# Hash sums of an attention kernel: two planes in one weight block, sums joined by two engines

## What was changed

For pairs i = 2 to 7 (`SPLIT_SUMS = 2`) the sums of queries and keys are made apart. GpSimd builds once, for each side, a weight block with 64 columns of the high plane and 64 columns of the low plane. A side's sums are four matmuls: the block with the high part, then with the low part of the queries or keys. 64 rows of the result hold the sums with the high plane, 64 those with the low plane. ScalarE copies the low rows out of PSUM into `q_raw`, VectorE adds the high rows to them there, and when both sides are there VectorE makes the bits in one more instruction. The query sums take a place of their own in the ring, in the first third of the step, the key sums at its end. GpSimd prepares the queries ahead of the keys for these pairs. The raw hash planes move into a part of `rec_wide`.

```diff
+        SPLIT_SUMS = 2
...
         for u in range(STEPS):
-            ring += [(v, j) for v, j in ((u + 1, 2), (u + 2, 0), (u + 2, 1)) if v < STEPS]
+            tiles = [(v, j) for v, j in ((u + 1, 2), (u + 2, 0), (u + 2, 1)) if v < STEPS]
             if u % 4 == 0 and u // 4 + 1 < PAIRS:
-                ring.append(("bits", u // 4 + 1))
+                if u // 4 + 1 >= SPLIT_SUMS:
+                    tiles.insert(1, ("q bits", u // 4 + 1))
+                tiles.append(("bits", u // 4 + 1))
+            ring += tiles
...
+            def join_planes():
+
+                gp.wait_ge(plane_hi_done, 1)
+                gp.wait_ge(plane_lo_done, 1)
+                for side in range(2):
+                    here, other = (slice(64 * half, 64 * half + 64) for half in (side, 1 - side))
+                    for part, columns in ((plane_hi, here), (plane_lo, other)):
+                        gp.tensor_scalar(plane_both[side][:, columns], f32(part[:, side, here]), 1.0, 1.0,
+                                         ALU.mult, ALU.mult).then_inc(planes_joined, 1)
...
+            def copy_low_sums(i, side):
+
+                name = ("q bits", "bits")[side]
+                r = place[name, i]
+                act.wait_ge(slot_full, r + 1)
+                act.activation(halves(bit_sum[64 * side:64 * side + 64, :]), slot_rows(r, 1 - side),
+                               ACT.Copy).then_inc(low_sums_copied, 1)
...
                 turned_hi(u, 2)
                 turned_hi(u, 3)
+                if ("q bits", u // 4 + 1) in place and u % 4 == 0:
+                    copy_low_sums(u // 4 + 1, 0)
                 if u + 1 < STEPS:
                     exp_tile(u + 1, 2)
...
                 if u + 2 < STEPS:
                     exp_tile(u + 2, 0)
+                if ("q bits", u // 4 + 1) in place and u % 4 == 0:
+                    copy_low_sums(u // 4 + 1, 1)
...
+            def add_sums(i, side):
+
+                r = place[("q bits", "bits")[side], i]
+                rows = slice(64 * side, 64 * side + 64)
+                dve.wait_ge(slot_full, r + 1)
+                dve.wait_ge(low_sums_copied, 2 * (i - SPLIT_SUMS) + side + 1)
+                dve.tensor_tensor(halves(bit_sum[rows, :]), slot_rows(r, side), halves(bit_sum[rows, :]),
+                                  ALU.add).then_inc(slot_taken, 1)
+
+            def split_bits(i):
+
+                dve.wait_ge(slot_taken, place["bits", i] + 1)
+                for s in range(2):
+                    dve.wait_ge(masks_in[s], MASKS * i)
+                dve.tensor_scalar(bits[:], bit_sum[:], bit_low[:, 0:1], bit_size[:, 0:1], ALU.is_gt,
+                                  ALU.mult).then_inc(bits_done, 1)
...
                 turned_lo(u, 2)
                 turned_lo(u, 3)
+                if ("q bits", u // 4 + 1) in place and u % 4 == 0:
+                    add_sums(u // 4 + 1, 0)
...
-                if ("bits", u // 4 + 1) in place and u % 4 == 0:
+                if ("q bits", u // 4 + 1) in place and u % 4 == 0:
+                    add_sums(u // 4 + 1, 1)
+                    split_bits(u // 4 + 1)
+                elif ("bits", u // 4 + 1) in place and u % 4 == 0:
                     bucket_bits(u // 4 + 1)
...
+            def joined_sums(i, side):
+
+                r = place[("q bits", "bits")[side], i]
+                pe.wait_ge(slot_taken, slot_free(r))
+                parts = ((q_hi, q_rounded), (q_lo, q_prepared)) if side == 0 else ((k_hi, k_rounded), (k_lo, k_prepared))
+                for m, (source, ready) in enumerate(parts):
+                    pe.wait_ge(ready, i + 1)
+                    for c in range(2):
+                        mm = pe.matmul(slot(r)[:, c, :], plane_both[side][:], source[:, c * HQ:(c + 1) * HQ],
+                                       start=(m == 0), stop=(m == 1))
+                mm.then_inc(slot_full, 1)
...
                 if u + 1 < STEPS:
                     scores(u + 1, 2)
+                if ("q bits", u // 4 + 1) in place and u % 4 == 0:
+                    if u // 4 + 1 == SPLIT_SUMS:
+                        pe.wait_ge(planes_joined, 4)
+                    joined_sums(u // 4 + 1, 0)
                 turn(u, 2)
                 turn(u, 3)
...
-                if ("bits", u // 4 + 1) in place and u % 4 == 0:
+                if ("q bits", u // 4 + 1) in place and u % 4 == 0:
+                    joined_sums(u // 4 + 1, 1)
+                elif ("bits", u // 4 + 1) in place and u % 4 == 0:
                     bit_sums(u // 4 + 1)
```

More of the change, by code:

```diff
@@ L148, in build @@
             rec_wide = sb("rec_wide", [P, S], F32, att)
-            plane = sb("plane", [P, 8, 32], F32, att)
             plane_hi = sb("plane_hi", [P, 2, P], F32R, att)
             plane_lo = sb("plane_lo", [P, 2, P], F32R, att)
+            plane_both = [sb(f"plane_both{side}", [P, P], F32R, att) for side in range(2)]
             proj_raw = sb("proj_raw", [P, P], F32, att)
-            plane_sign = rec_wide[:, 0:2 * P].rearrange("p (a c) -> p a c", a=8)
+            plane_sign, plane = (rec_wide[:, 2 * P * n:2 * P * (n + 1)].rearrange("p (a c) -> p a c", a=8) for n in range(2))
+            bit_sum = q_raw
         wb_hi = sb("wb_hi", [P, FB // 2 * 2 * DM], F32R)
@@ L289, in slot_free, with slot_rows @@
             return 0 if r < 2 or r == THIRD else 2 if r == THIRD + 2 else r - 1
+        def slot_rows(r, half):
+            return slot(r)[64 * half:64 * half + 64]
         def turned(m):
@@ L313, in build @@
         plane_lo_done = sem("plane_lo_done")
+        planes_joined = sem("planes_joined")
+        low_sums_copied = sem("low_sums_copied")
+        bits_done = sem("bits_done")
         low_step = sem("low_step")
@@ L447, in move_masks @@
             def move_masks(i, s):
-                sp.wait_ge(slot_taken, place["bits", i] + 1)
+                if i < SPLIT_SUMS:
+                    sp.wait_ge(slot_taken, place["bits", i] + 1)
+                else:
+                    sp.wait_ge(bits_done, i - SPLIT_SUMS + 1)
                 for dst, side in ((q_lomask, 0), (k_himask, 1)):
@@ L685, in prepare_qk, with round_k, round_q, low_k @@
                     gp.wait_ge(ops_in[s], MOVES * i)
+                if i < SPLIT_SUMS:
+                    round_k(i)
+                    round_q(i)
+                    low_k(i)
+                    low_q(i)
+                else:
+                    round_q(i)
+                    low_q(i)
+                    round_k(i)
+                    low_k(i)
+            def round_k(i):
                 gp.wait_ge(k_in, 16 * (i + 1))
                 gp.tensor_scalar(k_hi[:], k_raw[:], 1.0, 1.0, ALU.mult, ALU.mult).then_inc(k_rounded, 1)
+            def round_q(i):
                 gp.wait_ge(q_in, 16 * (i + 1))
                 gp.tensor_scalar(q_hi[:], q_raw[:], -SCALE, 1.0, ALU.mult, ALU.mult).then_inc(q_rounded, 1)
+            def low_k(i):
                 gp.wait_ge(k_rounded, i + 1)
                 gp.tensor_tensor(k_lo[:], k_raw[:], f32(k_hi[:]), ALU.subtract).then_inc(k_prepared, 1)
+            def low_q(i):
                 gp.wait_ge(q_rounded, i + 1)
@@ L730, in _ @@
             prepare_v(0)
+            join_planes()
             prepare_qk(1)
```

## The program it belongs to

```python
q_bits = (np.einsum('bhsd,dk->bhsk', q, proj) > 0).astype(np.int64)
k_bits = (np.einsum('bhsd,dk->bhsk', k, proj) > 0).astype(np.int64)
powers = 2 ** np.arange(n_bits)
q_bucket = np.sum(q_bits * powers, axis=-1)
k_bucket = np.sum(k_bits * powers, axis=-1)
mask = q_bucket[:, :, :, None] == k_bucket[:, :, None, :]
scores = scale * np.matmul(q, k.transpose(0, 1, 3, 2))
scores = np.where(mask, scores, -1000000000.0)
scores = scores - np.max(scores, axis=-1, keepdims=True)
attn = np.exp(scores)
attn = attn / (np.sum(attn, axis=-1, keepdims=True) + 1e-09)
return np.matmul(attn, v).astype(np.float32)
```

## Where the time went without the edit

| what | value |
|---|---|
| time, median of 3 runs | 882.74 us (882.01 to 882.83) |
| the profiled execution's own time | 881.37 us |
| its span | 879.6 us |
| TensorE matmul busy | 870.3 us (99%) |
| VectorE busy | 498.6 us (57%) |
| ScalarE busy | 328.0 us (37%) |
| GpSimd busy | 530.8 us (60%) |
| four steps of the attention (77.40 to 104.90 us): TensorE | 27.50 of 27.50 us |
| the same stretch: VectorE, ScalarE, GpSimd | 24.28, 22.89, 19.40 us |
| granted TensorE clock there | 1.00 |

### One profiled run, no edit

The page is one execution under the profiler, slowest core; times in us unless marked ns, Lnnn a source line. Parts: engine busy times, 40 slices in busy tenths (PEclk is TensorE's granted clock), DMA queues, the critical chain, the costliest instruction groups (busy, mean ns, idle before and its releaser), DMA issues. The chain is left out here.

```text
span 879.6 us, 14368 instructions
## 1 busy us (share of the span) xinstructions
PE 870.3 (99%) x5055; PEld 779.3 (89%) x5055; DVE 498.6 (57%) x991; ACT 328.0 (37%) x744; POOL 530.8 (60%) x653
## 2 busy tenths in 40 slices
PE   8999999999999999999999999999999999999998
PEld 7999999999888888899999999999999998878886
DVE  7988898889667841323233423243323333977763
ACT  6888888888411111111122122111111221333332
POOL 7478664563597439952049982079952289897700
PEclk9999999999999999999999999999999999999999
DMA  6786667854349863164043164051362333000001
GB/s 199 188 216 183 165 180 211 199 128 95 95 152 330 282 247 112 61 228 168 13 168 98 57 229 180 16 200 62 133 233 90 120 96 132 13 16 22 25 24 48
DMA packets 54878, 119.08 MB, mean 135 GB/s; under 512 B 7088, under 2 KB 28208, under 8 KB 52248
## 3 DMA queue, kind: packets, MB, share of 16 engines
q1 hardware_dynamic: 48424, 74.52, 28.9%
q10 hardware_dynamic: 6384, 43.65, 13.6%
HBM read 76.12 MB, written 18.51 MB: 108 GB/s over the span
## 5 line engine op out<-in xcount | busy, mean ns | idle before, releaser
L1105 ACT ACTIVATE g_hi<-c_even 128x512 fp32r<-128x512 f32 x36 | 22.8, 633 | 240.4 <-DVE c_even L1368 240.4
L1228 DVE TENSOR_SCALAR_CACHE_REDUCE masked<-bank 128x768 f32<-128x768 f32 x96 | 91.6, 956 | 13.8 <-PE bank L1564 7.4
L1235 DVE TENSOR_TENSOR pt_lo<-bank,pt_hi 128x384 fp32r<-128x384 f32 x192 | 97.5, 549 | 2.5 <-ACT pt_hi L992 2.4
L992 ACT ACTIVATE pt_hi<-bank 128x384 fp32r<-128x384 f32 x192 | 84.2, 491 | 26.7 <-PE bank L1575 26.6
L983 ACT ACTIVATE prob<-masked,row_min 128x768 f32<-128x768 f32 x96 | 90.2, 939 | 9.1 <-issue 5.4
L1362 DVE TENSOR_TENSOR c_odd<-bank,c_odd 128x256 f32<-128x256 f32 x36 | 15.3, 425 | 126.6 <-PE bank L1668 126.6
L766 POOL TENSOR_SCALAR wa_hi<-w_raw 128x512 fp32r<-128x512 f32 (+1 forms) x32 | 19.8, 619 | 106.2 <-PE bank L1668 80.5
L1575 PE MATMUL bank<-ident,prob 128*128 128x128 f32 x576 | 79.1, 272 | 0.9 <-ACT prob L983 0.4
L1647 PE MATMUL bank<-g_hi,wa_hi 128*128 128x512 f32 x192 | 75.2, 391 | 0.0
L1647 PE MATMUL bank<-g_hi,wb_hi 128*128 128x512 f32 x192 | 75.2, 391 | 0.0
L1648 PE MATMUL bank<-g_lo,wb_hi 128*128 128x512 f32 x192 | 75.1, 391 | 0.0
(11 more groups left out here) (304 smaller groups left out, 2573.8 us busy)
## 6 DMA issues: line engine op xcount, KB each, us to landing
x_all<-x_rows ACTq DMA_DIRECT2D x9, 2560.0 KB, 8.6
w_raw<-weights_in SPq DMA_DIRECT2D x72, 256.0 KB, 2.9
q_hihi<-q_hi SPq DMA_DIRECT2D x30, 192.0 KB, 4.0
x_all<-x_rows ACTq DMA_DIRECT2D x5, 1024.0 KB, 10.7
x_rows<-x_all SPq DMA_DIRECT2D x18, 256.0 KB, 4.2
w_raw<-weights_in SPq DMA_DIRECT2D x8, 512.0 KB, 6.7
t_rows<-form_tail SPq DMA_DIRECT2D x8, 512.0 KB, 5.1
form_tail<-x_rows ACTq DMA_DIRECT2D x4, 1024.0 KB, 11.3
```

The source lines that it names most:

```text
L992: act.activation(pt_hi[:, m % PT, :], turned(m), ACT.Copy).then_inc(pt_hi_done, 1)
L1228: dve.tensor_scalar(halves(masked[k % 3][:]), slot(r), CLAMP, None, ALU.min, ALU.min, accum_out=row_min[:, k % 3:k % 3 + 1]).then_inc(slot ...
L1235: dve.tensor_tensor(pt_lo[:, m % PT, :], turned(m), f32(pt_hi[:, m % PT, :]), ALU.subtract).then_inc(pt_lo_done, 1)
```

## Measured

Slower: a run takes 1.5% more time than it did.

| | before | after |
|---|---|---|
| time, median | 882.38 us (881.29 to 882.83, 4 runs) | 895.68 us (894.96 to 896.39, 4 runs) |
| ratio, with its 95% interval | | 1.015 (1.0138 to 1.0163) |
| span of the profiled execution | 879.6 us | 894.4 us |
| attention, from the start of the first to the start of the last product of the low parts with the values | 19.9 to 230.2, 210.3 us | 19.8 to 243.8, 224.0 us |
| from one pair's query sums to the next one's, mean of five | 27.35 us | 29.50 us |

The changed kernel is 13.3 us slower. The attention is 13.7 us longer in the traces (224.0 - 210.3). The two traced executions differ by 14.8 us (879.6, 894.4); the 1.1 us left over are no more than the spread of the executions (881.29 to 882.83, 894.96 to 896.39), so no loss is shown in the stages behind the attention. A pair costs 2.15 us more.

A forecast was written before the change was run, and what follows sets the result against it. TensorE was taken to set the attention's pace, busy all 27.50 us of a pair. Per pair -0.69 + 0.8 + 0.9 = +1.0 us, times six +6 us, gave 888.5 us, range 884.3 to 892.

The forecast's parts named there:

- What TensorE saves: Hash sums on TensorE: eight matmuls take 1.39 us in place of 2.08 for twelve, giving back 0.69 us per pair.
- The query sums: ScalarE's 768-column copy joins the chain emptying the value sums' bank; TensorE stands for nearly all of about 0.8 us.
- The key sums: Copy, addition and SBUF threshold precede VectorE's first subtraction, 1.3 to 1.8 us later; TensorE stands 0.7 to 1.2 us.
- VectorE: In the key sums' chain only: addition about 0.95 us and threshold from SBUF 0.5 to 1.0 us before the first subtraction.
- GpSimd: Its new order has q_lo ready just about when the query sums want it, and adds nothing in the sum.
- The idle time: ScalarE's and VectorE's idle time, some 3 to 4 us a pair, into which the copies might slip.
- the strongest way to the other side: Copies slip into idle time without holding a bank; only the 4.1 us gain remains: 878.6 us; faster by over 0.2%: 0.08.

## Review

### Why the prediction was right in direction and too small

The main cause of the 13.3 us: the hash sums now go through ScalarE and VectorE at points where TensorE waits for those two in order, once for the bank of the value sums and once for a bank of transposed blocks. By TensorE's own waits in the changed kernel a pair loses 0.97 us at the first, 1.58 us on the average at the second and 0.28 us one third later, and saves 0.70 us of matmuls: +2.1 us, where 2.15 (29.50 - 27.35) were measured. Without ScalarE's two copies the kernel took 886.1 in place of 895.7 us; with VectorE's work as before as well, pairs that had no other long wait took 26.67 to 26.95 us against 27.92.

- **What TensorE saves** was forecast as 0.69 us a pair. With eight matmuls and nothing else changed, a pair took 26.65 in place of 27.35 us in the trace, so the term is right there. The median of that run fell by 2.2 us and not by the 4.1 of six pairs (879.9 against 882.1, executions from 877.3 to 882.3), and why is open.
- **The query sums** were forecast to cost 0.8 us: ScalarE's copy of 768 columns goes ahead of the copy that empties the bank of the value sums. TensorE's wait there went from 0.17 to 1.14 us, and leaving that copy out gave 1.0 us a pair, 5.9 us in all. Right, and slightly small.
- **The key sums** were forecast at 0.7 to 1.2 us, 0.9 in the sum, and this is the term that was mis-sized: 1.46 to 1.75 us of wait over the six pairs, and 0.28 us more in the next third, which the sum did not have. The durations in it were about right (copy 0.80, addition 0.96, threshold out of SBUF 0.68 us). The step that failed counted the copy from the moment the sums are full, which takes ScalarE to be free then. It was not. In the pair whose query sums start at 102.99 its copy started at 110.47 with the sums full at about 109.8, since an exponential ran from 109.42, itself behind the issue of two transfers that ended at 109.03. What made ScalarE late is that TensorE comes to the transposes earlier relative to it, with 0.69 us of sums at the end of the step where 2.08 us used to let ScalarE and VectorE catch up: before, that exponential began 1.9 to 2.2 us ahead of the transposes in the six pairs; after, 0.2 to 0.5 us. ScalarE's copy on the query side has next to no part in it: with that copy left out the exponential began 0.2 to 0.6 us ahead, and the wait at the key sums was 1.34 to 1.75 us. With the key copy put ahead of the exponential and nothing else changed, ScalarE was free as the forecast had assumed: the wait was 1.1 us in all six pairs, inside the forecast 0.7 to 1.2, and the attention 2.8 us shorter.
- **VectorE** had in the prediction only its part in that chain. On its own, without any copy, its two additions and the threshold still made a pair 1.0 to 1.3 us longer than the threshold out of PSUM did (27.92 against 26.67 to 26.95). The query side then showed no wait longer than before; the loss stood at the key sums. There VectorE began 0.68 us after the start of the transposes and had an addition and a threshold to do, where before it began after 0.20 us with a threshold alone. The addition on the query side is 0.2 us of that at most: with it cut to two columns VectorE began after 0.50 us. In three of the six pairs the threshold also ran beside GpSimd, and took 1.09 to 1.17 in place of 0.68 us.
- **GpSimd** was said to add nothing, and in the changed kernel this is nearly so: `q_lo` ends at 102.94, the matmul that takes it starts at 103.34, and one pair of six shows 0.28 us. It was a narrow thing, though. With neither copy and VectorE's work as before, TensorE stood 1.35 and 2.12 us for it in two pairs. There GpSimd itself began late, 10.7 and 11.5 us after the first of the transfers that it waits for, against 8.7 to 8.8 in five of the changed kernel's pairs, while TensorE came at the same distance as always (12.4 to 12.5 us). Moving the query sums two thirds of a step ahead has thus a price that the other waits hid: these transfers now stand on TensorE's path.
- **The idle time** in the strongest way to the other side was put at 3 to 4 us a pair; by the rows it was 3.2 us on VectorE and 4.6 on ScalarE. No term hangs on it.

Taken out one after another, the parts give the same total: -0.70 (eight matmuls), +1.6 (the two copies, 29.50 - 27.92), +1.1 (VectorE, 27.92 less 26.83, the mean of the three intervals without a long wait), +0.2 left over (26.83 - 26.65), together +2.2 us, and times six 13 us, where +1.0 and 6 us were forecast. How much falls to the copies and how much to VectorE depends on the order in which they are taken out, since both stand in one chain. What most of the 0.2 us are stays open, and so does a schedule that keeps all of the work and still gains; none was tried.

### What to carry to other kernels

When work is moved off the engine that sets the pace, price it at the place in the receiver's order where it lands: follow what the paced engine waits for next (a bank, a slot) and ask how late the receiver already is at that moment, after the change. A block that is shortened on the pacing engine was also the others' time to catch up, so the same change takes slack from them while it adds work. And when a releaser in the trace ended within about 0.2 us of another candidate, look for a run in which the named one ended after the instruction that is said to have waited for it, or take one of the two away.

### What the runs showed of the hardware

- A threshold of 128 x 768 out of SBUF took 0.68 us, out of PSUM 1.08 us. The Trainium skill, "VectorE: DVE Perf Modes", section "Why PSUM operands drop a tier", says that a PSUM operand shuts out the mode in which VectorE uses both of its SBUF read ports; the two durations agree.
- That SBUF form pays for it beside GpSimd: 1.09 to 1.17 us for the same instruction with GpSimd at work, and up to 1.27 us for two columns that alone took 0.29. The PSUM form stayed at 1.07 us with GpSimd at work (105.34 to 106.41 with VectorE's work as before, GpSimd in `wa_lo` from 104.47 and `wa_hi` from 105.73).
- Half the partitions saved nothing. In the changed kernel's trace a copy between SBUF tiles on ScalarE took 0.83 to 0.85 us for 64 x 768 and 0.85 us for 128 x 768. On VectorE an addition of 64 x 768 with one input from PSUM took 0.96 us, a subtraction of 128 x 768 with both inputs from SBUF 0.95 us.
- With neither copy and VectorE's work as before, TensorE had a pause of 2.1 us for `q_lo`, and then ran at half the clock (columns: span, its length, busy time of PE, PEld, DVE, ACT and POOL with the instructions, granted clock, DMA share, GB/s):
```profile
126.00:128.70 2.70, 0.58 (x4) 0.26 (x3) 0.98 (x3) 0.23 (x2) 2.62 (x3) 0.96 0.54 149
128.70:130.00 1.30, 1.30 (x5) 1.21 (x6) 0.00 (x0) 0.00 (x0) 1.22 (x2) 0.50 0.00 0
130.00:132.00 2.00, 2.00 (x9) 2.00 (x8) 1.01 (x2) 1.47 (x3) 1.33 (x1) 0.52 0.00 0
132.00:135.00 3.00, 3.00 (x21) 2.96 (x21) 2.10 (x7) 1.68 (x5) 1.52 (x2) 1.00 0.81 178
```
Six transposes that have 0.82 us elsewhere had 1.49 us there, at 0.50, which is 1.2 of 2.4 GHz. The pauses of the changed kernel, up to 1.75 us, left the clock at 1.00, and so did one in the run without the copies and with two columns in VectorE's threshold and query addition (matmul due at 155.96, started at 157.70). From 128.70 to the scores at 132.00 are 3.30 us; the same work takes 1.70 us in the changed kernel (103.34 to 105.04), so the half clock holds 1.6 of the 30.45 us of that pair.
